# Moving one VectorE subtraction by four slots in a software-pipelined attention loop

## The diff under test

`k_lo` leaves its place in front of slot 0, where it served the next pair, and comes at the end of slot 4, behind the row maximum there, for the pair two further on. Pair 0 now makes `k_lo(2)`; pairs 14 and 15 make none.

```diff
+KLO_SLOT, KLO_AHEAD = 4, 2
...
-            def pair(p, i, par, before, more):
-                if before and more:
-                    k_lo(p + 1, 1 - par)
+            def pair(p, i, par, before, more, ahead):
                 for u in range(NU):
...
                     if u == 1 and before:
                         divide_main(p - 1)
+                    if u == KLO_SLOT and ahead:
+                        k_lo(p + KLO_AHEAD, par)
...
-            pair(0, 0, 0, False, True)
-            pair(1, 0, 1, True, True)
+            pair(0, 0, 0, False, True, True)
+            pair(1, 0, 1, True, True, True)
             with e.Fori(1, PAIRS // 2 - 1) as i:
                 for par in range(2):
-                    pair(2 * i + par, i, par, True, True)
-            pair(PAIRS - 2, PAIRS // 2 - 1, 0, True, True)
-            pair(PAIRS - 1, PAIRS // 2 - 1, 1, True, False)
+                    pair(2 * i + par, i, par, True, True, True)
+            pair(PAIRS - 2, PAIRS // 2 - 1, 0, True, True, False)
+            pair(PAIRS - 1, PAIRS // 2 - 1, 1, True, False, False)
```

## What the kernel has to compute

```python
scores = scale * np.matmul(q, k.transpose(0, 1, 3, 2))
cum = np.cumsum(np.maximum(s, 0.0), axis=-1)
scores = np.where(causal, -1000000000.0, scores + np.minimum(-(cum[..., :, None] - cum[..., None, :]), 0.0))
attn = np.exp(scores - np.max(scores, axis=-1, keepdims=True))
x = np.matmul(attn / (np.sum(attn, axis=-1, keepdims=True) + 1e-09), v)      # heads side by side
x = (((x @ w1) * (x @ w2)) @ w3) @ w_out
h = x @ w_in
solu = h * softmax(h)                                                        # softmax by rows
out = layernorm(solu) * g_ln @ w_out2
```

## Where the time went without the edit

| quantity | value |
|---|---|
| time, median of 3 (range) | 762.29 us (762.2 to 764.15) |
| profiled execution: its time, its span | 766.46 us, 764.7 us |
| PE / DVE / ACT / POOL busy over the span | 98% / 51% / 37% / 24% |
| from 100 to 120 us: PE / DVE / ACT / POOL busy | 20.00 / 15.87 / 13.59 / 14.74 us |
| one `k_lo` (L1049), shortest / median / longest of 16 | 1.50 / 2.01 / 2.42 us |
| row maximum of two units in a row (L1083), copy of unit 5 (L1092), last copy (L1089) | 1.25, 0.69, 0.42 us |
| share of the chain that ended last: PE / DVE / `k_lo` alone | 83% / 9% / 2% |

### Profiler output for the unedited kernel

One profiled execution on the slowest core, in us unless ns is written; L12 is line 12 of the kernel. 1 busy time (PEld: TensorE's weight loads), 2 busy tenths in 40 slices (PEclk: granted clock), 3 DMA queues, 4 the chain that ended last, 5 costly groups with the idle time before them and its releaser, 6 DMA issues.

```text
span 764.7 us, 12846 instructions
## 1 busy us (share of the span) xinstructions
PE 749.3 (98%) x4902; PEld 675.3 (88%) x4902; DVE 391.0 (51%) x622; ACT 284.4 (37%) x639; POOL 182.8 (24%) x177
## 2 busy tenths in 40 slices
PE   9998999999999999999999999999899999999998
PEld 8877888888888999999999999999788888888886
DVE  4875778778774321222212212124885665656653
ACT  3545676676774221222312212224123222322231
POOL 4516766665630270000000000003620000000000
PEclk9998999999999999999999999999999999999999
DMA  8695688676630060000000000000000000000001
GB/s 249 200 251 189 171 218 200 172 185 170 173 106 1 1 220 1 1 1 0 0 0 0 0 0 0 0 1 28 27 1 28 27 14 27 14 27 27 14 27 41
DMA packets 26056, 53.80 MB, mean 70 GB/s; under 512 B 5168, under 2 KB 13360, under 8 KB 26032
## 3 DMA queue, kind: packets, MB, share of 16 engines
q1 hardware_dynamic: 26032, 53.47, 24.9%
HBM read 41.19 MB, written 7.55 MB: 64 GB/s over the span
## 4 chain that ended last, share of the span: by engine, by line
PE 83%; DVE 9%; DMA 3%; SPq 2%; issue 1%; ACT 1%; POOL 1%; DVEq 0%; ACTq 0%; POOLq 0%
PE ps L678 26%; PE ps L795 13%; PE ps L770 12%; PE ps L741 12%; PE ps L603 6%; PE ps L635 4%; DVE kst L1049 2%; PE ps L779 2%; PE ps L572 2%; PE ps L573 2%; DMA w_raw<-w_out 2%; DVE wb_lo L1165 1%; DMA raw<-w 1%; PE ps L583 1%; PE ps L584 1%
## 5 line engine op out<-in xcount | busy, mean ns | idle before, releaser
L678 PE MATMUL ps<-x_hi,wa_hi 128*128 128x384 f32 x384 | 129.4, 337 | 0.8 <-DVE x_lo L1112 0.8
L678 PE MATMUL ps<-x_hi,wa_lo 128*128 128x384 f32 x384 | 129.0, 336 | 0.0
L678 PE MATMUL ps<-x_lo,wa_hi 128*128 128x384 f32 x384 | 128.9, 336 | 0.0
L1117 DVE TENSOR_TENSOR ab<-a_sb,ps 128x384 f32<-128x384 f32 x48 | 26.6, 554 | 194.2 <-ACT a_sb L893 194.2
L860 ACT ACTIVATE prob<-ps,nmax 128x128 f32<-128x128 f32 (+2 forms) x144 | 78.4, 551 | 49.3 <-DVE nmax L1083 49.3
L678 PEld LDWEIGHTS ps<-x_hi,wa_hi 128*128 128x128 f32 x384 | 72.6, 189 | 1.1 <-issue 1.0
L1083 DVE TENSOR_REDUCE nmax<-ps 128x1 f32<-128x384 f32 (+4 forms) x112 | 68.0, 620 | 10.8 <-PE ps L586 4.6
L678 PEld LDWEIGHTS ps<-x_lo,wa_hi 128*128 128x128 f32 x384 | 72.6, 189 | 0.0
L678 PEld LDWEIGHTS ps<-x_hi,wa_lo 128*128 128x128 f32 x384 | 72.5, 189 | 0.0
L893 ACT ACTIVATE a_sb<-ps 128x384 f32<-128x384 f32 x48 | 23.6, 492 | 127.2 <-PE ps L678 127.2
L603 PE MATMUL ps<-ident,prob 128*128 128x128 f32 x384 | 62.7, 286 | 6.4 <-DVE xT L1106 5.1
(11 more groups left out here) (133 smaller groups left out, 1533.7 us busy)
## 6 DMA issues: line engine op xcount, KB each, us to landing
qraw<-qT SPq DMA_DIRECT2D x32, 288.0 KB, 4.3
kraw<-kT SPq DMA_DIRECT2D x32, 288.0 KB, 4.8
kb<-kst SPq DMA_DIRECT2D x16, 288.0 KB
out<-osb SPq DMA_DIRECT2D x18, 256.0 KB, 2.0
vv<-v_main SPq DMA_DIRECT2D x16, 256.0 KB, 4.2
raw<-w SPq DMA_DIRECT2D x8, 512.0 KB, 6.7
w_raw<-w3T SPq DMA_DIRECT2D x7, 512.0 KB, 4.2
w_raw<-w_out SPq DMA_DIRECT2D x8, 256.0 KB, 4.8
```

The costliest lines, as they stand in the source:

```text
L678: mm = e.matmul(o, x[:, f, ws], y[:, k, :], start=(k == 0 and t == 0), stop=(k == KT - 1 and t == 2))
L1117: e.tensor_tensor(ab[:, f % 2, :], a_sb[:, f % 2, :], ps[:, 2 * (f % 2) + 1, 0:NT], ALU.mult)\
```

## Measured

Slower: a run takes 4.3% more time than it did.

The changed kernel takes 794.61 us (median of 4, 794.01 to 798.08) against 762.29 us (median of 4): ratio 1.0427, 95% interval 1.0394 to 1.0461, slower by 32.3 us. Its profiled execution took 794.01 us, with a span of 792.3 us. The spans differ by 27.6 us only, mostly because the profiled execution of before ran 4.2 us above its own median.

The account below looks back on a forecast made before the run. PE was taken to bound the steady attention loop. Net 0.8 - 0.25 = 0.55 us a pair, times 14, gave 7.5 us; 762.3 + 7.5 + 3 = 773 us, stated as 772.0 us, 80% range 764.5 to 780.0.

Parts of the forecast that it names:

- Direction and chain: Slot 4: k_lo overfills DVE's 1.36 us gap, delaying unit 5's copy and PE's last transpose; slower by over 0.3%, chance 0.83.
- The length of the subtraction: Slot 4: k_lo, almost wholly covered by POOL's 2.37 us q subtraction, takes 2.4 to 2.6 us.
- PE's wait: Slot 4: PE, ready for the last transpose at 160.18, waits about 0.8 us for the copy ending near 160.95.
- The start: Pair 0, slot 4: k_lo(2) waits for POOL's weight splitting, with copies and row maxima behind it; about 3 us once.
- The old place: In front of slot 0: k_lo delays DVE's first copy and tail division; costs 0.25 us a pair, 3.5 us over 14.
- The forecast of the other side: Slot 4: k_lo takes 1.5 to 1.7 us, PE barely waits, start hidden; 760 us; faster by over 0.3%, chance 0.09.

## Looking back

### Why the prediction was wrong

The main cause of the 32 us is a collision: in its new slot DVE's k-low subtraction comes 0.13 us after POOL has begun its long q subtraction, stands still until that ends and takes 3.45 us instead of the 1.35 us that it takes with the way free. PE then waits 1.78 us in each pair for the copy behind it. When POOL was made to begin only after it, with everything else as changed, the kernel took 759.7 us instead of 794.6; and with the subtraction put in front of the row maximum, so that it began first and no wait was added, 769.9.

- **Direction and chain: right.** The forecast of 772 us rested on the subtraction being too long for the gap in slot 4, so that the copy of unit 5 comes late and PE waits at the last transpose. That is the wait of the trace, and it was gone when the subtraction took 1.35 us.
- **The length of the subtraction: the step that failed.** The forecast took 1.5 us as its length alone and 2.42 us as its length beside POOL, and put 2.4 to 2.6 us for a nearly full overlap. It is no slowing that grows a little with the overlap: the instruction waits for the POOL instruction in progress to end and then needs 1.21 us, so its length is what is left of POOL's 2.37 us plus 1.21. That gives 3.45 us. The two rows of the kernel before already said so, had their ends been compared and not their lengths: POOL ended at 81.49, DVE at 82.70 us. Nor was 1.5 us its length alone: that one began at 41.63, and ended at 43.13, 1.22 us after a POOL subtraction of 64x128. Each of the 16 in the kernel before overlapped some POOL instruction; free, it takes 1.35 us. With POOL's instruction cut in half it took 2.36 us and the kernel 770.8 us, close to the forecast, which had the length of that case.
- **PE's wait: mis-sized with it.** 0.8 us a pair was forecast; it was 1.78 us. (Two slips in the sum don't matter: 14 times 0.55 is 7.7 and not 7.5, and terms that add to 773 were stated as 772.)
- **The clock: left out.** In 5 of the 12 pairs compared the granted TensorE clock was about 0.88 of full, so that part of the pair ran at 1.2 in place of 2.4 GHz, and the pair took 14.5 us instead of 12.9. That is 8 us in all. Before it fell, PE had stood for 1.78 us; with the wait taken away the loop's clock was 1.00 throughout, and so it was with 0.67 us of it left (POOL's instruction cut in half). The neighbouring pairs had the same wait and kept the clock, so the wait alone doesn't say which pair falls.
- **The start: right in kind, too small.** 3 us were forecast for pair 0, where the subtraction waits 6.9 us for POOL and the copies stand behind it. With the start put back as well, the kernel went from 759.7 to 754.7 us: 5.0 us.
- **The old place: worth more than thought.** The forecast gave 0.25 us a pair, from the one wait that the trace named (0.17 us). With the collision removed a pair took 10.96 us against 11.60 before, 0.64 us. Comparing two pairs instruction by instruction, 0.33 us lie between the tail scores and the seven transposes where the named wait was, and about 0.36 us in small gaps of the three slots after it, which no wait in the list had named. That these follow from DVE's lateness is inferred from the order, and one reading of the kernel before supports it: in its 12 pairs from 80 us on, the time from one subtraction's start to the next was its own length plus 9.63 to 9.70 us, whether it took 1.60 us (a pair of 11.23) or 2.42 (12.05). In its old place its length counted in full, though the list of waits named little of it. And that length was a collision as well: from 126 us on it stood behind a POOL instruction, a split of the MLP weights, and took about 2.01 us, 0.66 more than free. One such pair of the kernel before, in which POOL ends at 150.43 and DVE 1.22 us later:

```profile
149.16 1.27 POOL L467 TENSOR_TENSOR wa_lo<-raw,wa_hi 128x512 fp32r<-128x512 f32 x1
...
149.64 2.01 DVE L1049 SCALAR_TENSOR_TENSOR kst<-kraw,kst 64x1152 fp32r<-64x1152 f32 x1
```

With 1.35 us in place of 2.01 the same sum gives 10.98 us a pair, an estimate from these rows, and close to the 10.96 us of the new place with POOL held. So the gain may belong to the order of the two engines and not to the move. The kernel that would tell, with the subtraction left in its old place and POOL's split held behind it, was not run.

By differences of runs, the move with POOL held back and the old start gains 8.7 us (754.7 against 763.4 us for the kernel before in the same comparison), the new start costs 5.0 and the collision, with the clock that fell with it, 34.9. That they add up to 31.2 us slower, against 32.3 us measured first, is no check of its own: each is the step from one run to the next. The forecast of the other side, that POOL is out of step with it so that the subtraction is short, had the mechanism of the run with POOL held back. Its 760 us against the 759.7 measured is luck in part, since the start wasn't hidden (5.0 us) and the rest gave more back than the 3.5 us forecast. The sign of the whole change hung on which of two instructions began first, by about a tenth of a microsecond.

### What to carry to other kernels

Before moving a DVE instruction with two SBUF operands, look at which POOL instruction runs in the new place and at which of them begins first; compare ends, not only lengths, since the standing still is shown as busy time. If the order is close, fix it with a semaphore on the engine that has slack: POOL idled over 4 us a pair here, so holding it back cost nothing that reached PE, which was busy for all of the 10.96 us of a pair, while DVE's lateness did reach PE. Ask first whether such an order in the old place would do: here the rows suggest it, and no run tested it. A subtraction made two pairs ahead is also only as early as what makes its input: check the first round of a pipeline apart from the steady one.

### What the runs showed of the hardware

- A DVE instruction reading two SBUF operands and a POOL instruction excluded each other, whichever began first: `k_lo` ended 1.21 us after POOL's q subtraction in the kernel before and after, and POOL's small instruction (128x128, SBUF to SBUF) went from 0.29 to 1.48 us where DVE began 0.04 us earlier. The page "SBUF — State Buffer" of the Trainium skill, section "SBUF: two separate sides", states this: the port pair that the two share is an exclusive lock, and whichever starts first holds it for the whole instruction. The trace agrees; splitting POOL's instruction in two took 1.09 us off `k_lo`.
- DVE's reads of PSUM were not held: the copy of unit 5 took 0.69 us beside the same q subtraction (in the kernel before the copy began at 159.07, the subtraction ran from 157.35 to 159.72). The same page, section "Who interferes with whom", says that a DVE instruction with at most one SBUF input, outside the 2-port modes, does not contend with GpSimd; that row agrees.
- One kernel, with only the start put back, ran both modes in the execution that was traced, 11.0 us a pair and then 12.9 or 14.6 us; its times were 775.2 to 790.5 us. Which mode the loop was in went with whether POOL had to wait for q: the pairs with late data were the faster ones.
